# Identity products in the waits of TensorE's opening, all low weights of the first layer on VectorE, and another order of VectorE's side work

## The diff under test

The two last units of the first batch get slots of their own, and the side work of unit 0 is written out slot by slot (`side_zero`). VectorE makes all 12 low parts, GpSimd none. Products of the identity stand between the attention steps of the opening, and their counts change. The second chunk of unit 0 on TensorE has its scores ahead of its transposes, and its state increments inside `outputs`. The preparation of the next unit's first chunk (`bound_alpha`, `prepare_q`, `prepare_k`), before in slots 8 and 10, is in slot 7 for the units of three chunks. The second load of a chunk 5 (`load_again(5)`) is issued after all weight pieces instead of ahead of the last three.

```diff
@@ -43,18 +43,13 @@
 class Unit:
 
 
-    def __init__(self, n, b, c0, size, par, late=0):
+    def __init__(self, n, b, c0, size, par):
         self.n, self.b, self.c0, self.size, self.par = n, b, c0, size, par
         self.base = CHUNKS * b + c0
         self.cols = size * P
-        if size == UT:
-            self.scores, self.outputs = (1, 4, 7), (2, 5, 8)
-            self.q_slots, self.k_slots = {0: 1, 3: 2}, {2: 1, 4: 2}
-            self.next_slot, self.rows_slot = 8, 9
-        else:
-            self.scores, self.outputs = (2 + late, 5 + late), (3 + late, 6 + late)
-            self.q_slots, self.k_slots = {1 + late: 1}, {3 + late: 1}
-            self.next_slot, self.rows_slot = 7, 8
+        self.scores, self.outputs = (1, 4, 7), (2, 5, 8)
+        self.q_slots, self.k_slots = {0: 1, 3: 2}, {2: 1, 4: 2}
+        self.next_slot, self.rows_slot, self.range_slot = 7, 9, 4
 
     def first(self):
         return isinstance(self.n, int) and self.n == 0
@@ -79,7 +74,11 @@
         return (CHUNKS - 1) * self.b + self.c0 + c
 
 
-ONE = [Unit(0, 0, 0, 2, 1), Unit(1, 0, 2, 2, 0, late=1), Unit(2, 0, 4, 2, 1)]
+ONE = [Unit(0, 0, 0, 2, 1), Unit(1, 0, 2, 2, 0), Unit(2, 0, 4, 2, 1)]
+ONE[1].scores, ONE[1].outputs, ONE[1].range_slot = (5, 8), (6, 9), 7
+ONE[2].scores, ONE[2].outputs = (3, 5), (4, 6)
+ONE[2].q_slots, ONE[2].k_slots = {0: 0, 2: 1}, {1: 0, 4: 1}
+ONE[2].next_slot, ONE[2].rows_slot = 6, 7
 ONE += [Unit(2 * b + half + 1, b, UT * half, UT, half) for b in range(1, B) for half in range(2)]
 N1 = len(ONE)
 ONE_CHUNKS = B * CHUNKS
@@ -527,9 +526,8 @@
             load_again(3)
             split.dma(sp, ONE_W[PIECES:5])
             load_again(4)
-            split.dma(sp, ONE_W[5:9])
+            split.dma(sp, ONE_W[5:])
             load_again(5)
-            split.dma(sp, ONE_W[9:])
             def turn_top(b, done):
 
                 two = slice(b, b + 2)
@@ -724,16 +722,9 @@
             final_rows(ONE[0])
             for i in range(ONE[0].size):
                 inv_std(ONE[0], slice(i, i + 1))
-            pool.wait_ge(split.low_done, ONE_W[1] + 1)
-            split.low(pool, ONE_W[2])
-            pool.wait_ge(split.low_done, ONE_W[4] + 1)
-            for n in ONE_W[5:11]:
-                split.low(pool, n)
-            final_rows(ONE[1])
-            inv_std(ONE[1])
-            split.low(pool, ONE_W[11])
-            final_rows(ONE[2])
-            inv_std(ONE[2])
+            for u in ONE[1:3]:
+                final_rows(u)
+                inv_std(u)
             with pool.Fori(1, B) as b:
                 for half in range(2):
                     u = Unit(2 * b + half + 1, b, UT * half, UT, half)
@@ -813,7 +804,7 @@
                         copy_kT(u, c)
                     if slot == u.outputs[c]:
                         copy_y(u, c)
-                if slot == 4:
+                if slot == u.range_slot:
                     check_range(u)
                 for k in TRANSPOSES_ONE.get(slot, ()):
                     high_xT(u, k, g_col[:, k:k + 1])
@@ -864,11 +855,11 @@
             copy_kT(ONE[0], 1)
             split.high(act, ONE_W[1])
             copy_y(ONE[0], 1)
+            split.high(act, ONE_W[2])
             act.wait_ge(g_loaded, 16)
             for i in range(ONE[0].size):
                 for k in range(KD):
                     high_first(k, i)
-            split.high(act, ONE_W[2])
 
             def unit_one(u, side):
                 for j in range(JH):
@@ -876,13 +867,11 @@
                     side(j)
 
             def side_zero(j):
-                if j == 0:
-                    clamp(3)
+                if 0 < j < len(ONE_W) - 2:
+                    split.high(act, ONE_W[2 + j])
                 side_one(ONE[1], j)
-                if 3 + j < len(ONE_W):
-                    split.high(act, ONE_W[3 + j])
-                if j in (6, 9):
-                    clamp(4 + j // 9)
+                if j in (4, 8, 10):
+                    clamp({4: 3, 8: 4, 10: 5}[j])
 
             unit_one(ONE[0], side_zero)
             for u in range(1, N1 - 2):
@@ -1094,6 +1083,12 @@
                 if i == ONE[0].size - 1:
                     op.then_inc(m.xnT_ready, 1)
 
+            def final_statistics(u):
+                dve.wait_ge(y_final, u.n + 1)
+                for i in range(u.size):
+                    dve.wait_ge(x_ready, u.base + i + 1)
+                    statistics(u, i, x_rows(u)(i))
+
             def side_one(u, following, slot):
                 if slot in u.scores:
                     mask(u, u.scores.index(slot))
@@ -1101,21 +1096,16 @@
                     prepare_q(u, u.q_slots[slot])
                 if slot in u.k_slots:
                     prepare_k(u, u.k_slots[slot])
+                if slot == u.next_slot and following:
+                    bound_alpha(following)
+                    prepare_q(following, 0)
+                    prepare_k(following, 0)
                 if slot in u.outputs:
                     next_state(u, u.outputs.index(slot))
-                if slot == u.next_slot and following:
-                    if following.b > 0:
-                        bound_alpha(following)
-                    prepare_q(following, 0)
                 if slot == u.rows_slot:
-                    dve.wait_ge(y_final, u.n + 1)
-                    for i in range(u.size):
-                        dve.wait_ge(x_ready, u.base + i + 1)
-                        statistics(u, i, x_rows(u)(i))
+                    final_statistics(u)
                 if slot == u.rows_slot + 1:
                     normalise(u, x_rows(u), xn_one)
-                if slot == 10 and following:
-                    prepare_k(following, 0)
                 for k in TRANSPOSES_ONE.get(slot, ()):
                     low_xT(u, k, g_col[:, k:k + 1])
 
@@ -1210,10 +1200,6 @@
                     normalise(u, lambda i: rows[:, i, :], xn_two)
                 for k in TRANSPOSES.get(slot, ()):
                     low_xT(u, k)
-
-            def first_rows(i):
-                dve.wait_ge(x_ready, i + 1)
-                statistics(ONE[0], i, x[0][:, i, :])
 
             dve.wait_ge(zeros_done, 1)
             bound_chunk(0)
@@ -1229,15 +1215,15 @@
             split.low(dve, ONE_W[0])
             mask(ONE[0], 1)
             next_state(ONE[0], 1)
-            dve.wait_ge(y_final, 1)
-            first_rows(0)
-            first_rows(1)
+            final_statistics(ONE[0])
             normalise(ONE[0], x_rows(ONE[0]), xn_one, (0,))
+            bound_chunk(2)
             normalise(ONE[0], x_rows(ONE[0]), xn_one, (1,))
             for i in range(ONE[0].size):
                 for k in range(KD):
                     low_first(k, i)
-            bound_chunk(2)
+            split.low(dve, ONE_W[1])
+            split.low(dve, ONE_W[2])
 
             def unit_one(u, side):
                 for j in range(JH):
@@ -1246,15 +1232,39 @@
                 m.dve_residual(dve, u, x_rows(u))
 
             def side_zero(j):
+                u = ONE[1]
                 if j == 0:
-                    split.low(dve, ONE_W[1])
-                    prepare_q(ONE[1], 0)
+                    scan_forward(u, 0)
                 if j == 1:
-                    prepare_k(ONE[1], 0)
-                if j in (2, 3):
-                    dve.wait_ge(split.low_done, ONE_W[2] + 1)
-                    split.low(dve, ONE_W[1 + j])
-                side_one(ONE[1], ONE[2], j)
+                    scale_q(u, 0)
+                if j == 2:
+                    split.low(dve, ONE_W[3])
+                    split.low(dve, ONE_W[4])
+                if j == 3:
+                    prepare_k(u, 0)
+                if j == 4:
+                    split.low(dve, ONE_W[5])
+                    split.low(dve, ONE_W[6])
+                if j == 5:
+                    mask(u, 0)
+                if j == 6:
+                    split.low(dve, ONE_W[7])
+                    split.low(dve, ONE_W[8])
+                    prepare_q(u, 1)
+                    prepare_k(u, 1)
+                if j == 8:
+                    next_state(u, 0)
+                    split.low(dve, ONE_W[9])
+                    mask(u, 1)
+                    split.low(dve, ONE_W[10])
+                if j == 9:
+                    split.low(dve, ONE_W[11])
+                    next_state(u, 1)
+                    final_statistics(u)
+                if j == 10:
+                    normalise(u, x_rows(u), xn_one)
+                for k in TRANSPOSES_ONE.get(j, ()):
+                    low_xT(u, k, g_col[:, k:k + 1])
 
             unit_one(ONE[0], side_zero)
             for u in range(1, N1 - 2):
@@ -1372,7 +1382,7 @@
                                        v_in[:, s, head * D:(head + 1) * D], start=True, stop=True)
                 op.then_inc(u_summed, 1)
 
-            def outputs(u, c):
+            def outputs(u, c, and_increments=False):
                 s, g = u.slot(c), u.base + c
                 y, new = y_bank(u), u.new(c)
```

(21 more changed lines are left out.)

## The program it belongs to

```python
def _attn_ref(q, k, v, alpha):            # (4, 8, 768, 48) each, f32
    B, H, S, D = q.shape
    state = np.zeros((B, H, D, D)); y = np.zeros_like(q)
    for t in range(S):
        state = alpha[:, :, t, :, None] * state + np.einsum('bhd,bhe->bhde', k[:, :, t], v[:, :, t])
        y[:, :, t] = np.einsum('bhd,bhde->bhe', q[:, :, t], state)
    return y

def _moe_ref(x, g_ln, w_ch1, w_ch2):      # w_ch1 (384, 1536), w_ch2 (1536, 384)
    mu = x.mean(-1); var = ((x - mu) ** 2).mean(-1)
    xn = (x - mu) / np.sqrt(var + 1e-06) * g_ln
    return x + np.maximum(xn @ w_ch1, 0.0) @ w_ch2

def _moe2_ref(x, w_ch1, w_ch2):           # second layer, own weights, no g_ln
    u = x + np.real(np.fft.fft(np.fft.fft(x, axis=1), axis=2))
    un = (u - mean(u)) / np.sqrt(var(u) + 1e-06)
    return u + np.maximum(un @ w_ch1, 0.0) @ w_ch2

def reference(...):
    x = _attn_ref(q, k, v, alpha).transpose(0, 2, 1, 3).reshape(4, 768, 384)
    return _moe2_ref(_moe_ref(x, g_ln, w_ch1, w_ch2), moe2_w_ch1, moe2_w_ch2)
```

## The kernel as it stood

| | |
|---|---|
| time, median of 3 runs | 813.61 us (811.42 to 813.63) |
| the profiled execution | 810.83 us, span 809.3 us |
| TensorE matmul (PE) busy | 787.0 us, 97% |
| VectorE (DVE) busy | 465.6 us, 58% |
| ScalarE (ACT) busy | 219.5 us, 27% |
| GpSimd (POOL) busy | 70.1 us, 9% |

### Profiler output for the unedited kernel

One profiled execution on the slowest core, in us unless ns is written; L12 is line 12 of the kernel. 1 busy time (PEld: TensorE's weight loads), 2 busy tenths in 40 slices (PEclk: granted clock), 3 DMA queues, 4 the chain that ended last, 5 costly groups with the idle time before them and its releaser, 6 DMA issues.

```text
span 809.3 us, 13664 instructions
## 1 busy us (share of the span) xinstructions
PE 787.0 (97%) x5398; PEld 769.2 (95%) x5398; DVE 465.6 (58%) x1038; ACT 219.5 (27%) x433; POOL 70.1 (9%) x119
## 2 busy tenths in 40 slices
PE   6797999999999999999999999999999999999998
PEld 6787999899999999999999999999999999999998
DVE  7667676874747657657567685435643474342322
ACT  3334223231232222312324332212231222121211
POOL 1133000000000000000000500120003000210000
PEclk8699999999999999999999999999999999999999
DMA  9350233104030042223304431120000300000000
GB/s 243 82 149 26 57 106 100 56 15 128 30 103 30 30 127 76 75 94 102 127 1 127 145 120 50 59 98 30 1 30 11 105 12 0 29 0 30 1 30 30
DMA packets 29814, 53.89 MB, mean 67 GB/s; under 512 B 1916, under 2 KB 24700, under 8 KB 29756
## 3 DMA queue, kind: packets, MB, share of 16 engines
q1 hardware_dynamic: 29756, 53.10, 21.2%
HBM read 43.65 MB, written 13.37 MB: 70 GB/s over the span
## 4 chain that ended last, share of the span: by engine, by line
PE 84%; issue 6%; DVE 6%; DMA 1%; ACT 1%; POOL 0%; SPq 0%; POOLq 0%; DVEq 0%; ACTq 0%
PE h L95 12%; PE h L97 11%; PE acc L95 11%; PE h L96 11%; PE acc L97 11%; PE acc L96 11%; PE side_bank L1399 4%; PE side_bank L1357 2%; PE side_bank L1391 2%; PE side_bank L1407 2%; PE side_bank L96 2%; PE side_bank L97 2%; PE side_bank L95 1%; DVE F L981 1%; PE side_bank L1371 1%
## 5 line engine op out<-in xcount | busy, mean ns | idle before, releaser
L169 DVE SCALAR_TENSOR_TENSOR hT_low<-h,hT_high 128x384 fp32r<-128x384 f32 (+1 forms) x204 | 108.4, 532 | 199.1 <-ACT hT_high L164 198.8
L95 PE MATMUL h<-xnT_high,w_high 128*128 128x384 f32 (+1 forms) x612 | 206.3, 337 | 9.2 <-DVE hT_low L169 4.6
L97 PE MATMUL h<-xnT_high,w_low 128*128 128x384 f32 (+1 forms) x612 | 200.1, 327 | 0.0
L96 PE MATMUL h<-xnT_low,w_high 128*128 128x384 f32 (+1 forms) x612 | 200.0, 327 | 0.0
L95 PE MATMUL acc<-w_high,hT_high 128*128 128x384 f32 x576 | 195.0, 339 | 1.2 <-DVE hT_low L169 1.2
L97 PE MATMUL acc<-w_high,hT_low 128*128 128x384 f32 x576 | 193.5, 336 | 0.0
L164 ACT ACTIVATE hT_high<-h 128x384 fp32r<-128x384 f32 (+1 forms) x204 | 96.2, 471 | 357.9 <-PE h L97 357.8
L96 PE MATMUL acc<-w_low,hT_high 128*128 128x384 f32 x576 | 193.1, 335 | 0.0
L95 PEld LDWEIGHTS h<-xnT_high,w_high 128*128 128x128 f32 x612 | 115.9, 189 | 13.2 <-issue 5.0
L96 PEld LDWEIGHTS h<-xnT_low,w_high 128*128 128x128 f32 x612 | 116.1, 190 | 0.0
L97 PEld LDWEIGHTS h<-xnT_high,w_low 128*128 128x128 f32 x612 | 115.8, 189 | 0.0
(11 more groups left out here) (127 smaller groups left out, 784.2 us busy)
## 6 DMA issues: line engine op xcount, KB each, us to landing
stage<-w_dram SPq DMA_DIRECT2D x24, 384.0 KB, 4.0
x_scratch<-x_unit SPq DMA_DIRECT2D x8, 576.0 KB, 3.0
a_in<-alpha_dram SPq DMA_DIRECT2D x6, 672.0 KB, 5.1
q_in<-q_dram SPq DMA_DIRECT2D x6, 672.0 KB, 7.7
k_in<-k_dram SPq DMA_DIRECT2D x6, 672.0 KB, 9.1
v_in<-v_dram SPq DMA_DIRECT2D x6, 576.0 KB, 4.5
xb<-x_scratch SPq DMA_DIRECT2D x4, 576.0 KB, 4.0
xb<-x_turned SPq DMA_DIRECT2D x4, 576.0 KB, 6.6
```

The lines of the kernel that those rows point to most:

```text
L95: pe.matmul(out, wh, xh, start=start, stop=False)
L96: pe.matmul(out, wh, xl, start=False, stop=False)
L97: return pe.matmul(out, wl, xh, start=False, stop=stop)
L169: dve.scalar_tensor_tensor(out=self.hT[1][:, j % H_SLOTS, 0:u.cols], in0=self.hps[j % H_BANKS][:, 0:u.cols], scalar=0.0, in1=self.hT[0][:, ...
```

## Forecast, written ahead of the run

TensorE was taken to bound the kernel almost everywhere, busy for 97% of the span. From 813.6 us, less 4 for the opening and 7.5 for unit 0, with the preparation's move at 0, came 802 us, range 795.5 to 808.

## Measured

Run time went down by 1.0%.

The changed kernel takes 803.90 us (803.52 to 804.66), the kernel before 812.51 us (811.16 to 813.63) on the same chip. The ratio is 0.9896, with a 95% interval of 0.9874 to 0.9918. The profiled execution has a span of 802.7 us against 809.3.

What follows compares the result with a forecast made beforehand.

Steps and rivals of the forecast that it cites:

- The opening: TensorE's start: identity products keep the clock up, so the MLP begins about 4 us earlier.
- Unit 0: TensorE's idle time and low clock from 30, 60 and 70 us: 7 to 8 of some 10 us come back.
- GpSimd's low parts: Unit 0: 1.85 us each against VectorE's 0.95; moving eight frees staging places sooner and clears GpSimd's queue before row statistics.
- VectorE no longer prepares unit 2's first chunk in unit 0: Unit 0: VectorE loses this preparation from the stretch, counted towards the 7 to 8 us, without its own size.
- eight more low parts on VectorE: Unit 0: moving eight low parts from GpSimd costs VectorE 7.6 us.
- VectorE's fullest stretch: Unit 0's stretches: VectorE, busy for 8.1 us in the fullest, stays just behind TensorE.
- The move of the preparation: Preparations in slot 7 fill VectorE for several microseconds at once; counted as 0, with 1 us either way.
- two slots of lag: Preparations moved to slot 7: with this lag TensorE should not feel VectorE being full; counted as 0.
- The named way to a slower kernel: Identity products delay the opening, clock still falls, VectorE's bundles cost about 0.5 us per later unit: 816 us; slower, chance 0.03.

## Review

### Why the time came out as forecast, though one term was wrong

The main cause of the outcome: the change takes 13.6 us out of the opening and unit 0, and loses 6.9 us in units 1 and 2, above all because VectorE there waits for a load. With VectorE's preparation of the next unit put back late, the changed kernel took 797.63 us instead of 803.90, against 812.5 for the kernel before.

**The opening, forecast at about 4 us: right, a little too small.** The argument was that the identity products would keep TensorE's clock up. Before, TensorE was idle for 1.04 us until 12.64 us and for 1.14 us until 15.74 us, and the granted clock was 0.52 from 16 to 20 us and 0.50 from 20 to 25 us, the lower of its two levels (1.2 GHz); after the change it is 1.00 in both stretches (2.4 GHz). The first hidden product starts 5.3 us earlier. Putting TensorE's opening back in the changed kernel cost 4.4 us; making it alone on the kernel before gained 5.5 us. Leaving out only the later identity products cost 2.7 us, brought the half clock back and put the first hidden product 3.65 us later, so the products are the main part. The new order of steps is worth 0.6 us of that start at most; the rest is that the old opening spent 2.34 us on five identity products while the clock was already low. The Trainium skill (TensorE: Matmul & The Clock Gate, the part on the HAM clock gate) says that the clock granted follows how busy the array has been recently; by that rule, the trace agrees, since the products do no useful work and only fill waits.

**Unit 0, forecast at 7 to 8 us: right in size (8.3), in part by luck.** It leaned on GpSimd's low parts: 1.85 us each against 0.95 on VectorE. With late preparation, giving eight of them back to GpSimd cost only 2.5 us by the medians, with overlapping ranges. A second part was not spoken of: the last three weight pieces no longer stand in the DMA queue behind the second load of chunk 5, which in the kernel before waited 6.4 us for ScalarE's range check. This change of order alone, on the kernel before, gained 2.5 us. Putting order and check back on late preparation cost 3.7 us, but by the trace that is mostly another cause: ScalarE then had the check and a clamp in one slot, TensorE waited 2.1 us for a copy of ScalarE, and the clock was 0.50 from 45 to 50 us. That VectorE no longer prepares unit 2's first chunk in unit 0, which the forecast counted as a help, was worth nothing at the end: put back, it gave 798.61 us against 797.63, with overlapping ranges, because unit 1 gets back what unit 0 pays. If the two measured parts add, some 3 us of the 8.3 remain for the new slot of each step; that was not tried by itself.

The forecast priced eight more low parts on VectorE at 7.6 us of its time. Its busy time rose by 1.7 us only (465.6 to 467.3). In the kernel before, four of its operations in unit 0 were held while GpSimd made a low part, by 5.8 us together (the last section has the rows); in the changed kernel none was. The forecast also took 8.1 us for VectorE's fullest stretch of these; from 70 to 80 us it was busy for 8.7 us. Nothing in the sum hangs on it.

**The move of the preparation, forecast at 0 with 1 us either way: wrong.** The step that failed is the sentence that with two slots of lag TensorE would not feel a full VectorE. While units of three chunks run that is so: unit 3 took 52.6 us against 52.5. While unit 2 runs, the early preparation lengthens TensorE's wait for the normalised rows from 1.0 to 2.2 us, which cost 0.2 us where the clock held and 1.8 us in the changed kernel, where it fell. But the last unit of the first batch has slot 6, not 7, and the forecast priced VectorE's work there, not the loads it must wait for. They are issued after the range check of slot 4, and k lands 10.06 us after its issue. VectorE stood still for 2.46 us and 1.07 us, the low part of the next hidden tile came 9.95 us after the one before it, and TensorE idled 2.9 us and then ran at a clock of 0.60 and 0.54 from 96 to 100 us. Taking the early preparation out of that one unit alone gave 798.05 us, practically all of the 6.3 us that late preparation everywhere gains. Made alone on the kernel before, early preparation cost 3.8 us. So the term was 4 to 6 us on the wrong side of 0.

**The sum.** Forecast: 4 and 7.5 us gained, nothing lost, 11.5 us in all. In the two profiled executions 5.3 and 8.3 us were gained, 6.9 lost in units 1 and 2 and 0.1 in unit 3: 6.6 us. The medians differ by 8.6 us, 2 us more, since the profiled execution of the kernel before was 1.7 us faster than its median and that of the changed kernel 0.3 us slower; 0.7 us of this can be the opening, whose first hidden product came at 31.07 us there and at 31.75 us in two other kernels with the same opening, and the rest is open. The time fell within the stated range although a loss of 6.9 us was missing, because the range was wide and the two gains came out 2.1 us larger. Without the loss the kernel took 797.63 us, below the 802 forecast.

**The named way to a slower kernel** (identity products that delay the opening while the clock still falls, and VectorE's bundles in every later unit) did not come: the clock held in the opening, and unit 3, the first of three chunks, took 52.6 us against 52.5. The danger was in one unit, and it was a load.

The next wait was in the page all the time: after the change TensorE waited 1.9 us in slot 8 of unit 0 for a state that VectorE could have made a slot earlier. With late preparation and this step in slot 7 the kernel takes 794.69 us.

### What to carry to other kernels

When work is moved earlier, price what it waits for and not only what it costs: find the issue of its loads, what that issue waits for, and add the time to landing. Price it for each unit that has slots of its own; the general case can be free and the special one dear. And read the clock behind every wait before two runs are compared: eight low parts moved to GpSimd showed 0.7 us between two kernels with a stall of the same length, because the clock fell behind it in one of them only, and 2.5 us without the stall. And when a change is put back into another order of work, look at what waited: an old order of loads cost 3.7 us there mostly by two jobs in one slot of ScalarE, as the trace has it, and hardly by late loads.

### What the runs showed of the hardware

- The same wait of 2.2 us of TensorE cost 0.2 us in one kernel and 1.8 us in another against the unit with a wait of 1.0 us (unit 2: 42.8, 43.0 and 44.6 us). The clock fell only in the last. A stall of 2.9 and 2.8 us in unit 1 did the same: 40.5 us with a clock of 0.60 and 0.54 behind it, 39.0 us where the clock stayed at 1.00. The length of a wait alone does not give its price; the row of the clock has to be read beside it.
- VectorE's operations can be held for the length of a GpSimd operation. Before, a low part on GpSimd ran from 34.20 to 36.06 us, and one of VectorE's four scans from 34.03 us took 1969 ns, where the median is 398; in the changed kernel the longest of twelve was 415 ns. A copy of 112x4 took 1340 ns where the two others took about 174; it ended at 48.94 us, and GpSimd's two low parts of that time at 48.90. A state product (1914 ns, median 353) and a normalisation of rows (1989 ns, the other one 468) ran beside GpSimd's low parts of 65.84 and 73.33 us. The first fence is the kernel before, the second the changed one (ns min/median/max):

```profile
L981 DVE TENSOR_TENSOR_SCAN F<-a_safe,zeros x12: 392/398/1969, 34.0 to 69.1; 112x128 f32<-112x128 f32 x12
...
L991 DVE COPY F_inv<-F_end_inv x3: 171/174/1340, 38.2 to 76.2; 112x4 f32<-112x4 f32 x3
...
L1062 DVE TENSOR_TENSOR state<-state_sum,F x4: 349/353/1914, 51.9 to 66.1; 48x192 f32<-48x192 f32 x4
...
L1075 DVE TENSOR_SCALAR xn_one<-x_unit,mean_var,rstd x2: 468/1228/1989, 73.4 to 75.3; 128x384 f32<-128x384 f32 x2
```

```profile
L970 DVE TENSOR_TENSOR_SCAN F<-a_safe,zeros x12: 395/397/415, 28.1 to 69.7; 112x128 f32<-112x128 f32 x12
```

  The Trainium skill (SBUF — State Buffer, SBUF: two separate sides) describes an exclusive lock on a pair of ports that the two engines share, which the loser waits out; the rows agree. So a low part on GpSimd cost VectorE up to 1.6 us besides, which is more than the 0.95 us of doing it itself. Four of the eight collided so, and together they held VectorE for 5.8 us, against 7.6 us for making all eight.
